# Half of the first layer's tokens moved into the rank-15 stream, attention packed beside the other half

## What was changed

The first layer keeps its first 1536 tokens in four blocks of 384; its last 1536 tokens become two superblocks at the head of the stream, with silu on VectorE and outputs that are evicted by ScalarE, added by GpSimd and stored to `y1`. The weights of both layers are summed into parts, on VectorE and no longer on GpSimd, five parts of three sums a run. The rows of attention beyond the sixth chunk go to DRAM (`x1`) and come back. A position is now three matmuls and not nine (9 positions a step); 14 units come ahead of the first layer, 82 are spread over 312 positions, turned at one position, scored two later, and put out one after that.

```diff
-BLOCKS = (256, 384, 384, 512, 512, 512, 512)
+BLOCKS = (384, 384, 384, 384)
...
-TB = 512
+TB = 384
 N1 = NF * NB1
+STEP = 9
...
-NSB = B * S // SB2
+NL1 = (B * S - FIRST[NB1]) // SB2
+NST = NL1 + B * S // SB2
...
-PAIRS2 = NSB * TRIPLES
+PAIRS2 = NST * TRIPLES
...
-NPREP = 4 * 2 * TRIPLES
+LAYER_RUNS = 2 * TRIPLES
+NPREP = 2 * LAYER_RUNS * NPARTS
+PREP_FIRST = 40
+UNIT_SPAN = STEP * NF * (NB1 - 1) - 12
...
+STEPS = (((1, 4, 7, '+'), (2, 4, 2, '-')),
+         ((1, 1, 2, '-'), (1, ('here', 1), ('last', 1), '-')),
+         ((0, 0, ('last2', 1), '+'), (1, 4, 8, '+'), (2, 0, 1, '+'), (2, ('here', 2), 4, '-')),
+         ((2, 5, 8, '+'), (0, 3, ('here', 2), '-'), (0, ('here', 0), 0, '-'), (0, ('here', 0), 6, '+')),
+         ((2, 3, ('last', 2), '-'), (1, 5, 2, '-'), (1, ('here', 1), 3, '-'), (0, 4, 6, '+'), (0, ('here', 0), 7, '+')))
...
-LEAD = 10
+LEAD = 14
...
+        begins = {n * UNIT_SPAN // (UNITS - LEAD): LEAD + n for n in range(UNITS - LEAD)}
...
         def scores_at(at):
-            return begins.get(at - 1)
+            return begins.get(at - 2)
 
         def outputs_at(at):
-            return begins.get(at - 2)
+            return begins.get(at - 3)
...
+        part_begins = {PREP_FIRST + 20 * (i // NPARTS) + 3 * (i % NPARTS): i for i in range(NPREP)}
+        part_begins.update({PREP_FIRST + 4 * NPREP + 5 * f: NPREP + f for f in range(NF)})
...
+            def evict(q, c):
+                if layer_of_pair(q) != 0:
+                    return
+                act.wait_ge(rows_done, CB2 * q + c + 1)
...
+                act.copy(place, rows_bank[c % 2][:, 0:DM]).then_inc(evicted, 1)
...
+            def part_sums(i):
+                m, part = divmod(i, NPARTS)
+                dve.wait_ge(prep_in, 16 * (m + 1))
...
+                for e, (n, first, second, op) in enumerate(STEPS[part]):
+                    if i and (e == 0 or isinstance(first, tuple) or isinstance(second, tuple) or part == 2):
+                        dve.wait_ge(prep_step, steps_done[0])
+                    dve.tensor_tensor(place(0, n), term(first), term(second),
+                                      ALU.add if op == '+' else ALU.subtract).then_inc(prep_step, 1)
+                    steps_done[0] += 1
...
+            def silu_out(p, u):
+                if layer_of_pair(p) != 0:
+                    return
+                dve.wait_ge(sig2_done, 6 * p + out_place(u))
+                dve.tensor_tensor(sig[:, u, :], up[u][:, 0:J2], sig[:, u, :], ALU.mult).then_inc(silu2_done, 1)
...
-            for n in range(N1):
-                beside(3 * n)
-                gate(n)
-                beside(3 * n + 1)
-                value(n)
-                beside(3 * n + 2)
-                if n >= 1:
-                    down(n - 1)
-            down(N1 - 1)
-            pe.wait_ge(xlo_done, NC)
+            for at in range(STEP * N1):
+                n, q = divmod(at, STEP)
+                beside(at)
+                if q < KC:
+                    gate(n, q)
+                elif q < 2 * KC:
+                    value(n, q - KC)
+                elif n >= 1:
+                    down(n - 1, q - 2 * KC)
+            for m in range(KC):
+                down(N1 - 1, m)
+            pe.wait_ge(xhi_done, NC)
```

More of the change, by code:

```diff
@@ L151, in fused_attention_ffn @@
         part_in = stage[:, 0, :].rearrange("p (k c) -> p k c", k=KC)
-        part_sum = [stage[:, 1, 4 * P * a:4 * P * (a + 1)] for a in range(2)]
+        part_sum = [stage[:, 1, 3 * P * a:3 * P * (a + 1)] for a in range(2)]
         powT = hid[:, :, :].rearrange("p a t -> p (a t)")[:, 0:PAIRS * (P + 1)].rearrange("p (a t) -> p a t", a=PAIRS)
@@ L188, in fused_attention_ffn @@
         prep_lo = sem("prep_lo")
-        prep_stored = sem("prep_stored")
+        prep_single = sem("prep_single")
+        prep_stored = [sem("prep_stored0"), sem("prep_stored1")]
+        rows_stored = sem("rows_stored")
+        x_stored = [sem("x_stored0"), sem("x_stored1")]
+        x_back_in = [sem("x_back_in0"), sem("x_back_in1")]
+        xb_hi = sem("xb_hi")
+        xb_lo = sem("xb_lo")
+        y1_rows = [sem(f"y1_rows{b}") for b in range(NL1)]
+        w_rows2_in = [sem(f"w_rows2_in{t}") for t in range(TRIPLES)]
         rows_in = [sem("rows_in0"), sem("rows_in1")]
@@ L260, in scores_at, with chunk_ended_at, split_at, steps_before @@
         def scores_at(at):
-            return begins.get(at - 1)
+            return begins.get(at - 2)
         def outputs_at(at):
-            return begins.get(at - 2)
-        def chunk_after(a):
+            return begins.get(at - 3)
+        def chunk_ended_at(at):
+            a = outputs_at(at)
             return a // PAIRS if a is not None and a % PAIRS == PAIRS - 1 else None
-        def chunk_ended_at(at):
-            return chunk_after(outputs_at(at))
         def input_at(at):
[L274 to L282, removed]
+            return chunk_ended_at(at - 5)
+        def split_at(at):
+            n, q = divmod(at, STEP)
+            m = {2: 4 + 2 * n, 6: 5 + 2 * n}.get(q)
+            return m if m is not None and m < NF else None
+        part_begins = {PREP_FIRST + 20 * (i // NPARTS) + 3 * (i % NPARTS): i for i in range(NPREP)}
+        part_begins.update({PREP_FIRST + 4 * NPREP + 5 * f: NPREP + f for f in range(NF)})
+        def steps_before(i):
+            return sum(len(STEPS[e % NPARTS]) for e in range(i))
+        def part_at(at):
+            return part_begins.get(at)
+        def back_at(at):
+            j, place = divmod(at, STEP * NF)
+            m = {60: 0, 70: 1, 80: 2}.get(place)
+            return (j + 1, m) if m is not None and DIRECT * P <= FIRST[j + 1] < FIRST[NB1] else None
         def block_of(c):
@@ L300, in carries_before, with turn_bank, input_bank, input_read @@
             return (US - 2 * PAIRS) * (a // US) + min(max(a % US - PAIRS, 0), US - 2 * PAIRS)
-        def unit_bank(a):
-            return ps_g if a < LEAD and a % 2 else ps_t
+        users = [("unit", a) for a in range(LEAD)]
+        for at in range(STEP * N1):
+            if input_at(at) is not None:
+                users.append(("input", input_at(at)))
+            if turns_at(at) is not None:
+                users.append(("unit", turns_at(at)))
+        def turn_bank(user):
+            return (ps_t, ps_x)[users.index(user) % 2]
+        def unit_bank(a):
+            return turn_bank(("unit", a))
+        def input_bank(c):
+            return (ps_y, ps_y, acc[2])[c] if c < 3 else turn_bank(("input", c))
+        def input_read(c):
+            return (xlo_done, c + 1) if c < DIRECT else (xhi_done, c + 1)
         def increment_of(a):
@@ L404, in store_y1, with store_down, store_x, x_all_stored @@
                 sp.dma_start(y1[:, :, FIRST[j]:FIRST[j + 1]], y_stage[:, :, 0:BLOCKS[j]]).then_inc(y1_stored, 16)
+            def store_down(f):
+                sp.wait_ge(*wlo_of(f))
+                down = arena[:, f * SLICE:(f + 1) * SLICE].rearrange("p (h n) -> p h n", h=2)[:, :, 2 * DM:3 * DM]
+                sp.dma_start(w_down[0, :, f * 2 * DM:(f + 1) * 2 * DM].rearrange("p (h n) -> p h n", h=2),
+                             down.bitcast(f32)).then_inc(rows_stored, 16)
+            x_sent, prep_sent = [0, 0], [0, 0]
+            def store_x(c):
+                sp.wait_ge(xhi_done, c + 1)
+                t0 = P * (c - DIRECT)
+                sp.dma_start(x1[:, :, t0:t0 + P], x_out[:, c % 2, :, :]).then_inc(x_stored[c % 2], 16)
+                x_sent[c % 2] += 16
+            def x_all_stored():
+                for slot in range(2):
+                    sp.wait_ge(x_stored[slot], x_sent[slot])
+            def load_back(j, m):
+                i = KC * (j - 2) + m
+                if i >= 2:
+                    sp.wait_ge(xb_lo, i - 1)
+                x_all_stored()
+                t0 = FIRST[j] - DIRECT * P
+                sp.dma_start(x_back[:, i % 2, :].bitcast(f32), x1[:, m, t0:t0 + TB]).then_inc(x_back_in[i % 2], 16)
             def load_part(m):
@@ L475, in _ @@
             load_chunk(5)
-            for m in range(8, NF):
-                load_weights(m)
+            load_weights(8)
+            load_weights(9)
             load_chunk(6)
[L479 to L511, removed]
+            load_weights(10)
@@ new lines, in _ @@
+            load_weights(11)
+            for at in range(STEP * N1):
+                c = chunk_ended_at(at - 1)
+                if c is not None and 7 <= c + 3 < NC:
+                    load_chunk(c + 3)
+                c = input_at(at - 2)
+                if c is not None and c >= DIRECT:
+                    store_x(c)
+                if back_at(at + 10) is not None:
+                    load_back(*back_at(at + 10))
+                if at == PREP_FIRST - 4:
+                    load_part(0)
+                i = part_at(at - 4)
+                if i is not None:
+                    store_part(i)
+                    if i % NPARTS == NPARTS - 1 and i + 1 < NPREP:
+                        load_part((i + 1) // NPARTS)
```

(256 more changed lines are left out.)

391 lines of the change are left out of this document (208 added, 183 removed), and 14 rows, old and new, of the table WEIGHTS_OF.

## The computation

```python
def _attn_ref(r, k, v, w, u):                 # B, H, S, D = 4, 8, 768, 48
    for t in range(S):
        cur = np.einsum('bhd,bhe->bhde', u[None] * kt, vt)
        y[:, :, t] = np.einsum('bhd,bhde->bhe', rt, state + cur)
        state = w[None, :, :, None] * state + np.einsum('bhd,bhe->bhde', kt, vt)
...
def _moe_ref(x, w_gate, w_val, w_out, rms_g): # 3072 tokens, 384 wide, 1536 hidden
    xn = x / np.sqrt(np.mean(x * x, axis=-1, keepdims=True) + 1e-06) * rms_g
    g = xn @ w_gate
    return (g * (1.0 / (1.0 + np.exp(-g))) * (xn @ w_val)) @ w_out
...
def _moe2_ref(x, w_gate, w_val, w_out):
    return (1.0 / (1.0 + np.exp(-(x @ w_gate))) * (x @ w_val)) @ w_out
```

## The kernel as it stood

| | |
|---|---|
| time, median of 3 runs | 1048.8 us (1047.71 to 1052.58) |
| profiled execution: its own time | 1052.07 us |
| profiled execution: span in the trace | 1050.3 us |
| PE busy | 1028.9 us, 98% of the span |
| DVE busy | 642.2 us, 61% |
| ACT busy | 473.0 us, 45% |
| POOL busy | 480.8 us, 46% |

### One profiled run, no edit

One profiled execution on the slowest core, in us unless ns is written; L12 is line 12 of the kernel. 1 busy time (PEld: TensorE's weight loads), 2 busy tenths in 40 slices (PEclk: granted clock), 3 DMA queues, 4 the chain that ended last, 5 costly groups with the idle time before them and its releaser, 6 DMA issues. The chain is left out here.

```text
span 1050.3 us, 17792 instructions
## 1 busy us (share of the span) xinstructions
PE 1028.9 (98%) x6018; PEld 963.5 (92%) x6018; DVE 642.2 (61%) x1266; ACT 473.0 (45%) x1148; POOL 480.8 (46%) x583
## 2 busy tenths in 40 slices
PE   8989999999999999999999998999999999999997
PEld 8888999999888888888888887999999999999997
DVE  4678455665455454555444546768766866686674
ACT  3444333433433343333333425557555755575551
POOL 5446264676466356545221921725362634262221
PEclk9999999999999999999999999999999999999998
DMA  6444122324223132222123268655665575556521
GB/s 155 114 114 114 31 76 76 109 78 124 84 82 106 38 106 89 86 62 90 53 69 121 90 228 289 206 164 158 212 199 156 154 252 152 162 157 195 165 75 48
DMA packets 129888, 132.29 MB, mean 126 GB/s; under 512 B 80129, under 2 KB 100098, under 8 KB 129282
## 3 DMA queue, kind: packets, MB, share of 16 engines
q1 hardware_dynamic: 129794, 131.10, 41.9%
HBM read 101.19 MB, written 29.88 MB: 125 GB/s over the span
## 5 line engine op out<-in xcount | busy, mean ns | idle before, releaser
L687 POOL TENSOR_TENSOR xh<-stage,xh 128x384 fp32r<-128x384 f32 x93 | 95.9, 1053 | 209.6 <-ACT xh L895 208.2
L1463 PE MATMUL acc<-xh,arena 128*128 128x512 f32 (+2 forms) x756 | 169.2, 368 | 0.6 <-DVE xh L1125 0.5
L1422 PE MATMUL ps_g<-xh,arena 128*128 128x512 f32 (+2 forms) x756 | 168.8, 367 | 0.1
L1422 PE MATMUL ps_v<-xh,arena 128*128 128x512 f32 (+2 forms) x756 | 168.7, 367 | 0.0
L1463 PEld LDWEIGHTS acc<-xh,arena 128*128 128x128 f32 x756 | 128.7, 189 | 16.6 <-DVE xh L1125 1.4
L1422 PEld LDWEIGHTS ps_g<-xh,arena 128*128 128x128 f32 x756 | 129.0, 189 | 15.6 <-DVE xh L1104 0.3
L1422 PEld LDWEIGHTS ps_v<-xh,arena 128*128 128x128 f32 x756 | 128.9, 189 | 15.2
L804 ACT COPY dec<-ps_t 64x128 f32<-64x128 f32 x182 | 47.3, 260 | 166.2 <-PE ps_t L1375 165.0
L835 ACT CAST xh<-hid 128x512 fp32r<-128x512 f32 (+2 forms) x84 | 47.0, 559 | 131.5 <-DVE hid L1120 130.5
L1510 PE MATMUL acc<-arena,xh 128*128 128x384 f32 x288 | 96.9, 336 | 2.1 <-DVE xh L1179 2.1
L1511 PE MATMUL acc<-arena,xh 128*128 128x384 f32 x288 | 96.9, 337 | 0.0
(11 more groups left out here) (217 smaller groups left out, 2443.3 us busy)
## 6 DMA issues: line engine op xcount, KB each, us to landing
arena<-w_parts SPq DMA_DIRECT2D x160, 384.0 KB, 3.5
w_parts<-xh SPq DMA_DIRECT2D x24, 512.0 KB, 2.7
raw<-in_r SPq DMA_DIRECT2D x24, 192.0 KB, 2.8
raw<-in_k SPq DMA_DIRECT2D x24, 192.0 KB, 3.5
raw<-in_v SPq DMA_DIRECT2D x24, 192.0 KB, 3.6
w_down<-xh SPq DMA_DIRECT2D x12, 384.0 KB, 2.6
dec<-y SPq DMA_DIRECT2D x4, 1152.0 KB, 7.4
arena<-w_down SPq DMA_DIRECT2D x4, 1152.0 KB, 6.7
```

The source lines that it names most:

```text
L687: pool.tensor_tensor(h_part(p, u, 1), sig[:, u, :], h_part(p, u, 0).bitcast(f32), ALU.subtract).then_inc(hlo2_done, 1)
L1422: last = pe.matmul(out_ap, lhs, rhs, start=(done == 0), stop=(done == total - 1))
L1463: last = pe.matmul(acc[m][:, 0:tokens(n)], x, z, start=(f == 0 and e == 0), stop=(f == NF - 1 and e == 2))
```

## On the chip

Slower: a run takes 14.3% more time than it did.

The kernel after takes 1199.56 us (median of 4 runs, 1198.86 to 1201.45) against 1048.7 us: a ratio of 1.1434, 95% interval 1.1402 to 1.1465. The change costs 151 us; 1,043 us was predicted. The profiled execution has a span of 1199.6 us.

The account below looks back on a forecast made before the run. TensorE was taken to set the time where the change acts: 1,049 us, less 12 saved on matmuls (437 to 225 + 200 = 425), plus 6 of stalls, gives 1,043 us, range 1,026 to 1,069.

Parts of the forecast that it names:

- the rates: TensorE's prices: stream matmul 0.174 us, 512-column first-layer matmul 0.225 us; halved first layer 225 us, unit about 1.7 us.
- The slack in the order: Stretch with attention: the order's slack should cover most waiting for masks and VectorE, leaving 6 us of stalls.
- VectorE's estimated total: Stretch with 82 units: gating 67, attention 98, chunks and splits 48, sums 70 to 90; 283 to 303 us.
- The rival: Beside attention VectorE saturates, 82 units each wait some 0.4 us for masks: 30 us, total 1,067; slower overall 0.35.
- The price of a sum: Weight sums moved to VectorE: about 0.3 us per 128-column sum, more beside GpSimd; about 230 cost 70 to 90 us.
- the two added superblocks: At the stream's head: 1,152 matmuls at the stream's old rate, 200 us, replacing half of the first layer.

## Afterwards

### Why the prediction was wrong

**The main cause.** The kernel takes 151 us more, because the first layer's stage, from its first matmul to the first product of the stream of superblocks behind it, does not get shorter as its matmuls do: 511 us where the rates gave 389. The preparation of both layers' weights (sums of blocks on VectorE, splits into a high and a low part on ScalarE and GpSimd, loads and stores on SyncE) now stands in the same in-order queues as the handovers of a denser attention; in TensorE's longest wait for the mask that VectorE puts on the scores, 5.0 us, VectorE had 4.1 us of sums to do first. Without the preparation the kernel took 1108.8 us, 91 us less. The outputs of a unit (one pair of heads of one chunk of attention) stood one position, three matmuls, behind its scores, and that cost most of the rest: three positions behind gave 30 us back (1169.4 us), and without the preparation 35 us (1073.7 us). The two together are 126 of the 151 us.

**The rates were right.** The prediction priced the stream's matmul at 0.174 us, the halved first layer at 225 us and a unit at 1.7 us of TensorE. The stream still does 576 matmuls in 100 us. The stage before took 594.7 us; less the 212 us of matmuls taken out, plus 6 for stalls, it should have taken 389, and with the preparation gone and the outputs later it took 388.4. That it met to 1 us is in part luck: the sum leaves out that four units moved ahead of the stage, 7 us at 1.7 each, and in that run TensorE still stood idle for 22 us of the stage.

**The step that failed** was "The slack in the order should cover most of it; I put 6 us on stalls". It set VectorE's estimated total for the stretch with attention, 283 to 303 us, beside TensorE's 300 and took a total no larger than TensorE's for one that fits. The estimate of the work was right: VectorE was busy 300 us up to the last mask. But that stretch took 416 us, of which VectorE was busy 72% and TensorE 82%: neither was full. A unit passes TensorE, ScalarE, TensorE, VectorE and TensorE again, and a new one begins about every four positions of three matmuls; each handover waits for whatever stands ahead of it in a queue, and a distance of three matmuls, 0.52 us, hides little of such a delay. The stalls of the whole stage measured 129 us and not 6: 511.3 less the 382.7 that the rates leave. Against the run without preparation and with later outputs the stage is 123 us longer: TensorE stood idle for 74 us more, and as many matmuls kept it busy 49 us longer, a part of which is a lower clock, told at the end.

**The rival had the right wait and the wrong reason.** The prediction's way to a slower kernel was that VectorE saturates and each unit waits some 0.4 us for its mask, 30 us in all. TensorE did wait for the mask, 49 us between 60 and 500 us, but also 25 us for ScalarE's copies of a unit's transposes (its turn), its clock fell, and VectorE, busy 72%, did not saturate. With the sums on VectorE put back alone into the kernel without preparation it took 1149.2 us, so the sums cost 40 us and the splits, loads and stores about 50. With only the sums moved back to GpSimd it took 1230.2 us: ScalarE stood 86 us before the splits, waiting for them. So it was not VectorE as the place of the sums that made the loss: on GpSimd the same sums beside the same attention cost more.

**The price of a sum** was put at 0.3 us, "more beside GpSimd", and some 230 of them at 70 to 90 us. The median is 292 ns, but the longest is 1148 ns; the 238 sums between 60 and 480 us took 98 us, and all 272 take 115 us. The direction was right and the size too small. Of the five sums that started from 309.4 to 313.3 us, four stood beside GpSimd's work and took 750 to 1087 ns; the fifth, with GpSimd idle, took 293 ns. These sums read two operands from SBUF. The Trainium skill says, in "GPSIMD Engine Reference", section Specifications, that GpSimd's interfaces to SBUF are shared with VectorE and contend with instructions that have two SBUF inputs; the trace agrees, with 0.29 against 1.06 us.

**Two terms were left out.** The prediction's sum has nothing for the four more units ahead of the first layer; the lead, the stretch before the first layer, grew by 17 us, about 4 us a unit. A likely reason, not tested, is that there no matmuls of the layer cover the handovers. And the two added superblocks took 216 us, not 200; TensorE's waits between 570 and 860 us come to 11 us of that, half of it where two superblocks begin. These two terms are why the kernel with neither the preparation nor the short distance, 1073.7 us, was still some 20 us slower than the kernel before: in its trace the stage was 206 us shorter, as the rates gave, but the lead 13 us and the stream 215 us longer.

**Left open.** How the 50 us of the preparation's other parts divide between the work on ScalarE and GpSimd and the waits between queues. Spreading its stages over more positions gained nothing with all sums in place (1203.6 us) and gave 12 us with 192 of the 272 sums left out (1164.2 us, timed once, to 1152.3 us, two runs 8 us apart). How much of the loss is TensorE's lower clock, and not its waits, is not separated either.

### What to carry to other kernels

Engine totals below the bottleneck's total do not show that work fits beside it: look at the longest thing that can stand ahead of a handover in each in-order queue, and compare it with the distance, in time, between the handover and its user. Before a stage is made denser, ask what side work shares its queues, and price that stage with the side work left out: here that run, with one distance changed, came within some 7 us of what the rates gave for the stage. Moving side work to another engine can just move the wait: here ScalarE stood between, and waited for the sums instead.

### What the hardware showed

VectorE's sums of two 128-column operands in SBUF took from 274 to 1148 ns, the long ones beside busy GpSimd: the 174 that ran with GpSimd idle took at most 294 ns, and each of the 66 over 400 ns overlapped an instruction of GpSimd. The mean was 435 ns, and still 371 ns in the kernel without preparation but with these sums, where GpSimd had no splits of the weights' parts to do.

```profile
L1277 DVE TENSOR_TENSOR stage<-stage x272: 274/292/1148, 109.5 to 515.6; 128x128 f32<-128x128 f32 x136
...
L1277 DVE TENSOR_TENSOR stage<-stage x5: 293/1060/1087, 309.4 to 313.3; 128x128 f32<-128x128 f32 x5
```

TensorE's clock was lower as well. The mean granted clock was 0.962 of 2.4 GHz over the kernel after and 0.94 in the stage, where TensorE was busy 81%; it was 0.996 before, with 1.00 in the stage and TensorE busy 99% of it. Without the preparation it was 0.986, and 0.946 with the sums on GpSimd. With the outputs later it stayed at 0.962, although 30 us of waiting went, so the clock does not follow the waits alone; no run tests what lowers it. In the trace 61 us of the stage ran at 1.2 GHz, against none before and 14 us without the preparation and with later outputs. Over the whole trace, matmuls whose median is 334 ns took up to 689 ns. An estimate of the most that this can have cost, over the whole kernel, taking half of the time at 1.2 GHz as lost: 0.038 x 1,200 = 46 us, against 4 before.
